# Expert groups by batches of 576 tokens in pieces of 288, in place of tiles of 384

## What was changed

From expert group 1 on, the unit is a batch of 576 tokens, whose up products are formed as eight pieces (four slices by two halves of 288 tokens) that go round through banks 5 to 7. An even batch writes four blocks of down products (banks 0 to 3), and its last 64 tokens are kept in the hidden tiles; the odd batch after it writes five, the first of them (bank 4) from these 64 tokens and its own first 64. The four weight products of a half group are formed in one even batch, one ahead of each slice, in bank 4. The four rows of the next group's weights are split in batch 1. Of the 18 blocks that are turned, eight rather than twelve are turned in the last expert group, and four, three and three in the first three feed-forward tiles.

```diff
-FIRST_TURN_TILE = 2
-EARLY_TURNS = 3 * (TILES - FIRST_TURN_TILE)
-FFN_TURNS = 3
+EARLY_TURNS = 2 * WIDE_BLOCKS
+FFN_TURNS = (WIDE_BLOCKS, REST_BLOCKS, REST_BLOCKS)
+PIECE = SEQ // 2
+MAIN_BLOCKS = SEQ // P
+TAIL = SEQ - MAIN_BLOCKS * P
+BATCH_UPS = 2 * SLICES
+H_BANKS = 3
...
+def part_columns(batch, piece):
+    if batch % 2 == 0:
+        return [(piece * PIECE, 0, PIECE)]
+    if piece == 0:
+        return [(MAIN_BLOCKS * P + TAIL, 0, TAIL), (0, TAIL, PIECE - TAIL)]
+    return [(PIECE - TAIL, 0, PIECE)]
+
+def batch_blocks(batch):
+    main = [(j, j * P) for j in range(MAIN_BLOCKS)]
+    return main if batch % 2 == 0 else [(MAIN_BLOCKS, MAIN_BLOCKS * P)] + main
...
-        FIRST_H_BANK, H_BANK, WP_LATER_BANK = 6, 3, 7
+        FIRST_H_BANK, H_BANK, WP_LATER_BANK = 6, 5, MAIN_BLOCKS
...
+        def h_bank(n):
+            return H_BANK + n % H_BANKS
...
-                for f in range(SLICES):
-                    pe.wait_ge(h_split, step - SLICES + f + 1)
-                    up(tile, f, bank[:, H_BANK + f, 0:TILE])
-                for f in range(SLICES):
-                    for at_slice, of_group, s, pair in weight_products(group, tile):
-                        if at_slice == f:
-                            pe.wait_ge(wp_split, FIRST_PRODUCTS + 2 * product_index(of_group, s, pair))
-                            pe.wait_ge(row_split, of_group * SLICES + pair + 1)
-                            weight_product(s, pair, bank[:, WP_LATER_BANK, :])
...
-                    pe.wait_ge(h_split, step + f + 1)
-                    for j in range(BLOCKS):
-                        if f == 0:
-                            pe.wait_ge(block_added, blocks - BLOCKS + j + 1)
-                        down(par, f, j)
+                for n in range(BATCH_UPS):
+                    if n >= H_BANKS:
+                        pe.wait_ge(h_split, ups + n - H_BANKS + 1)
+                    f, piece = n // 2, n % 2
+                    up_part(b, f, piece * PIECE, PIECE, bank[:, h_bank(n), 0:PIECE]).then_inc(up_done, 1)
+                pe.wait_ge(block_added, blocks)
+                for f in range(SLICES):
+                    if products:
+                        of_group, s = products
+                        pe.wait_ge(wp_split, FIRST_PRODUCTS + 2 * product_index(of_group, s, f))
+                        pe.wait_ge(row_split, of_group * SLICES + f + 1)
+                        weight_product(s, f, bank[:, WP_LATER_BANK, :])
...
+                    pe.wait_ge(h_split, ups + 2 * f + 2)
...
+                    for at_bank, column in batch_blocks(b):
+                        down(par, f, at_bank, part_hi[f][:, column:column + P], part_lo[f][:, column:column + P])
...
             for group in range(1, MOE_GROUPS):
-                for tile in range(TILES):
-                    for f in range(SLICES):
-                        relu_low(steps_before(group, tile) + f, f, H_BANK + f)
-                    products, turns = weight_products(group, tile), early_turns(group, tile)
-                    for _, of_group, s, pair in products[:1]:
-                        later_low(of_group, s, pair, WP_LATER_BANK)
...
-                    if 1 <= tile <= SLICES:
-                        weight_row_low(group + 1, tile - 1)
-                    for _, of_group, s, pair in products[1:]:
-                        later_low(of_group, s, pair, WP_LATER_BANK)
...
-                    add_tile(group, tile)
+                for b in range(BATCH):
+                    for n in range(BATCH_UPS):
+                        piece_low(group, b, n)
+                    if weight_products(group, b):
+                        of_group, s = weight_products(group, b)
+                        for pair in range(PAIRS):
+                            later_low(of_group, s, pair, WP_LATER_BANK)
+                    for i in early_turns(group, b):
+                        block_low(i)
+                    if b == 1:
+                        for row in range(SLICES):
+                            weight_row_low(group + 1, row)
+                    add_tile(group, b)
```

More of the change, by code:

```diff
@@ L65 @@
 WIDE_H_BANK = (6, 7, 4, 5)
-FIRST_TURN_TILE = 2
-EARLY_TURNS = 3 * (TILES - FIRST_TURN_TILE)
-FFN_TURNS = 3
+EARLY_TURNS = 2 * WIDE_BLOCKS
[3 more added lines that the diff above has]
+TAIL = SEQ - MAIN_BLOCKS * P
+PAIR_BLOCKS = 2 * SEQ // P
+BATCH_UPS = 2 * SLICES
+GROUP_UPS = BATCH * BATCH_UPS
+H_BANKS = 3
 SMALL_H = 2.0 ** -6
@@ L134, in build_program @@
         hb = WIDE * 4
-        hp = TILE * 4
-        part_hi = [sb(f"part_hi{i}", "hidden", i * hp, [P, TILE], F32R) for i in range(SLICES)]
-        part_lo = [sb(f"part_lo{i}", "hidden", (SLICES + i) * hp, [P, TILE], F32R) for i in range(SLICES)]
+        fb = TILE * 4
+        first_hi = [sb(f"first_hi{i}", "hidden", i * fb, [P, TILE], F32R) for i in range(SLICES)]
+        first_lo = [sb(f"first_lo{i}", "hidden", (SLICES + i) * fb, [P, TILE], F32R) for i in range(SLICES)]
+        columns = MAIN_BLOCKS * P + 2 * TAIL
+        part_hi = [sb(f"part_hi{i}", "hidden", i * columns * 4, [P, columns], F32R) for i in range(SLICES)]
+        part_lo = [sb(f"part_lo{i}", "hidden", (SLICES + i) * columns * 4, [P, columns], F32R)
+                   for i in range(SLICES)]
         h_hi = [sb(f"h_hi{i}", "hidden", i * hb, [P, WIDE], F32R) for i in range(SLICES)]
@@ L278, in ffn_steps_before, with ups_before @@
             return (group - MOE_GROUPS) * WIDE_STEPS + tile * SLICES
[L280 to L283, removed]
+        def ups_before(group, batch):
+            return GROUP_STEPS + (group - 1) * GROUP_UPS + batch * BATCH_UPS
+        EXPERT_UPS = ups_before(MOE_GROUPS, 0)
         def first_block(tile):
@@ L288, in first_block, with ffn_blocks_before, blocks_before @@
             return tile * WIDE_BLOCKS
[L290 to L293, removed]
+        def ffn_blocks_before(group, tile):
+            return group * ALL_BLOCKS + first_block(tile)
+        def blocks_before(group, batch):
+            return group * ALL_BLOCKS + batch // 2 * PAIR_BLOCKS + batch % 2 * MAIN_BLOCKS
         def x_part(tile, width, low, kd):
@@ L306, in x_block, with turns_of, weight_products, early_turns @@
             return x_turned[:, start:start + KD * width].rearrange("p (c t) -> p c t", c=KD)[:, :, j * P:(j + 1) * P]
+        def turns_of(tile):
+            start = EARLY_TURNS + sum(FFN_TURNS[:tile])
+            return range(start, start + FFN_TURNS[tile]) if tile < len(FFN_TURNS) else range(0)
         def turn_bank(i):
-            return WP_LATER_BANK if i < EARLY_TURNS else i % 2
+            for tile in range(len(FFN_TURNS)):
+                if i in turns_of(tile):
+                    return i - turns_of(tile)[0]
+            return WP_LATER_BANK if i < PAIRS else h_bank(BATCH_UPS - H_BANKS)
+        def h_bank(n):
+            return H_BANK + n % H_BANKS
         def up_half(group):
             return group % 2 if group >= MOE_GROUPS else 0
[L314 to L326, removed]
+        def weight_products(group, batch):
+            if batch == 0:
+                return group, 1
+            if batch == 2 and not (isinstance(group, int) and group + 1 == MOE_GROUPS):
+                return group + 1, 0
+            return None
+        def early_turns(group, batch):
+            if isinstance(group, int) and group + 1 == MOE_GROUPS and batch >= 2:
+                return range(PAIRS * (batch - 2), PAIRS * (batch - 1))
+            return range(0)
         block = ctx.enter_context(nc.Block())
@@ L388, in _ @@
             for t in range(WIDE_TILES):
-                sp.wait_ge(block_added, blocks_before(GROUPS - 1, t + 1))
+                sp.wait_ge(block_added, ffn_blocks_before(GROUPS - 1, t + 1))
                 sp.dma_start(out[:, WIDE_BLOCKS * t:WIDE_BLOCKS * (t + 1), :],
@@ L392, in _ @@
             for i in range(WIDE_TILES * WIDE_BLOCKS, ALL_BLOCKS):
-                sp.wait_ge(block_added, blocks_before(GROUPS - 1, 0) + i + 1)
+                sp.wait_ge(block_added, ffn_blocks_before(GROUPS - 1, 0) + i + 1)
                 sp.dma_start(out[:, i, :], acc[:, i, :]).then_inc(stored, 16)
@@ L545, in _, with up_part, down @@
             turn_a1(1)
-            def up(tile, f, to):
[L548 to L557, removed]
+            def up_part(b, f, first, width, dest):
+                tokens = slice(first, first + width)
+                for g in range(KEY_TILES):
+                    w_hi, w_lo = wp_hi[b][:, g, f * P:(f + 1) * P], wp_lo[b][:, g, f * P:(f + 1) * P]
+                    nc.tensor.matmul(dest, w_hi, a2_hi[b][:, g, tokens], start=(g == 0), stop=False)
+                    nc.tensor.matmul(dest, w_hi, a2_lo[b][:, g, tokens], start=False, stop=False)
+                    mm = nc.tensor.matmul(dest, w_lo, a2_hi[b][:, g, tokens], start=False,
+                                          stop=(g == KEY_TILES - 1))
+                return mm
+            def up(tile, f, to):
+                for b, first, width, column in pieces(tile):
```

(175 more changed lines are left out.)

## What the kernel has to compute

```python
p_packed = sm_attn(p, k, v)                 # 32 packed rows per head
out = sm_attn(q, p_packed, p_packed)        # 4 batches, 8 heads, 576 tokens, head size 64
x = out.transpose(0, 2, 1, 3).reshape(2304, 512)
y = 0
for e in range(4):                          # F = 1024
    h = np.maximum(x @ w1[e], 0.0)
    y += pn[:, e:e + 1] * (h @ w2[e])       # pn: normalised domain probabilities
h = y @ w_in                                # 512 x 2048
g = h - np.tanh(h)
return g @ w_out
```

## The kernel as it stood

| | before |
|---|---|
| median of three runs | 1146.23 us |
| the profiled execution's own time | 1145.64 us |
| its span | 1143.8 us |
| granted TensorE clock, mean | 0.993 |
| TensorE matmul, busy | 1117.2 us (98%) |
| VectorE, busy | 709.0 us (62%) |
| ScalarE, busy | 420.5 us (37%) |
| chain that ended last, TensorE's share | 93% |
| high part of a hidden slice, 384 columns, ScalarE (L803) | 491 ns |
| low part of a hidden slice, 384 columns, VectorE (L1086) | 557 ns |
| TensorE busy from 374 to 450 us, an expert stretch | 76.0 us of 76.0 |

### Its profile

The page is one execution under the profiler, slowest core; times in us unless marked ns, Lnnn a source line. Parts: engine busy times, 40 slices in busy tenths (PEclk is TensorE's granted clock), DMA queues, the critical chain, the costliest instruction groups (busy, mean ns, idle before and its releaser), DMA issues.

```text
span 1143.8 us, 14601 instructions
## 1 busy us (share of the span) xinstructions
PE 1117.2 (98%) x5769; PEld 957.9 (84%) x5769; DVE 709.0 (62%) x1229; ACT 420.5 (37%) x795; POOL 1.6 (0%) x7
## 2 busy tenths in 40 slices
PE   7698999999999999999999999999999999999998
PEld 5476688888888888888888888888888888888887
DVE  6756855455455555545454555478877786877666
ACT  3222333233232333333332333245454444545343
POOL 0000000000000000000000000000000000000000
PEclk9898999999999999999999999999999999999999
DMA  9321010100101101101101001000000100000011
GB/s 365 128 84 42 19 56 19 38 19 31 44 2 38 37 1 37 38 2 38 37 1 56 19 19 38 19 19 19 34 4 19 37 19 19 18 1 1 37 74 56
DMA packets 11905, 45.25 MB, mean 40 GB/s; under 512 B 1344, under 2 KB 1344, under 8 KB 10432
## 3 DMA queue, kind: packets, MB, share of 16 engines
q1 hardware_dynamic: 11840, 44.34, 10.9%
HBM read 39.62 MB, written 4.72 MB: 39 GB/s over the span
## 4 chain that ended last, share of the span: by engine, by line
PE 93%; DVE 5%; issue 1%; ACT 1%; DVEq 0%
PE bank L564 11%; PE bank L566 11%; PE bank L565 11%; PE bank L554 6%; PE bank L556 6%; PE bank L555 6%; PE bank L658 6%; PE bank L656 6%; PE bank L665 6%; PE bank L657 6%; PE bank L667 6%; PE bank L666 6%; PE bank L491 1%; PE bank L492 1%; PE bank L493 1%; PE bank L447 1%
## 5 line engine op out<-in xcount | busy, mean ns | idle before, releaser
L564 PE MATMUL bank<-down_hi,part_hi 128*128 128x512 f32 x576 | 227.8, 396 | 1.6 <-DVE acc L1096 1.6
L566 PE MATMUL bank<-down_hi,part_lo 128*128 128x512 f32 x576 | 226.1, 393 | 0.0
L565 PE MATMUL bank<-down_lo,part_hi 128*128 128x512 f32 x576 | 225.9, 392 | 0.0
L803 ACT ACTIVATE part_hi<-bank 128x384 fp32r<-128x384 f32 x192 | 94.2, 491 | 321.6 <-PE bank L556 321.5
L1086 DVE SCALAR_TENSOR_TENSOR part_lo<-bank,part_hi 128x384 fp32r<-128x384 f32 x192 | 106.9, 557 | 125.6 <-ACT part_hi L803 125.5
L554 PE MATMUL bank<-a_hi,wp_hi 128*128 128x384 f32 (+1 forms) x512 | 157.6, 308 | 6.8 <-issue 3.6
L556 PE MATMUL bank<-a_hi,wp_lo 128*128 128x384 f32 (+1 forms) x512 | 156.7, 306 | 0.0
L555 PE MATMUL bank<-a_lo,wp_hi 128*128 128x384 f32 (+1 forms) x512 | 156.4, 305 | 0.0
L1002 DVE TENSOR_TENSOR wp_lo<-bank,wp_hi 64x512 fp32r<-64x512 f32 x112 | 77.1, 689 | 101.1 <-ACT wp_hi L763 99.3
L564 PEld LDWEIGHTS bank<-down_hi,part_hi 128*128 128x128 f32 x576 | 109.0, 189 | 26.7 <-issue 3.3
L566 PEld LDWEIGHTS bank<-down_hi,part_lo 128*128 128x128 f32 x576 | 108.8, 189 | 23.2
(11 more groups left out here) (100 smaller groups left out, 1444.7 us busy)
## 6 DMA issues: line engine op xcount, KB each, us to landing
stage<-weights SPq DMA_DIRECT2D x44, 512.0 KB, 3.3
qT<-q_t SPq DMA_DIRECT2D x4, 1152.0 KB, 8.1
vS<-v_s SPq DMA_DIRECT2D x4, 1024.0 KB, 6.2
kT<-k_t SPq DMA_DIRECT2D x3, 1152.0 KB, 5.5
out<-acc SPq DMA_DIRECT2D x3, 1024.0 KB, 4.3
raw_rows<-weights SPq DMA_DIRECT2D x4, 512.0 KB, 10.3
out<-acc SPq DMA_DIRECT2D x6, 256.0 KB, 2.2
kT<-k_t SPq DMA_DIRECT2D x2, 576.0 KB, 4.8
```

What stands on the lines that cost most here:

```text
L564: nc.tensor.matmul(to, s_hi, w_hi, start=(f == 0), stop=False)
L565: nc.tensor.matmul(to, s_hi, w_lo, start=False, stop=False)
L566: mm = nc.tensor.matmul(to, s_lo, w_hi, start=False, stop=(f == SLICES - 1))
```

## Timing with the edit

New time over old: 1.0107, so slower.

The changed kernel takes 1158.2 us (median of four runs, 1157.14 to 1160.41), the kernel before 1146.28 us beside it: a ratio of 1.0107, with a 95% interval of 1.0095 to 1.0119. It is slower by about 12 us.

The account below looks back on a forecast made before the run. The prediction took TensorE to bound the kernel in the expert groups. From 1146 us, minus 12 for cheaper pieces, plus 23 for waits in 13 even batches and 1.5 for turned blocks, it forecast about 1158.5 us, between 1146 and 1167.

Parts of the forecast that it names:

- The saving: matmuls of 288 columns at 133 ns, 12 us in all: Expert groups' up products: 32 pieces of six 288-column matmuls take 25.6 us a group, not 27.3; 12 us gained over seven groups.
- Each later product waits 0.2 us for the bank, 0.5 us a batch: Even batches: weight products share bank 4, free after 3.08 us but wanted after 2.95; each later one waits about 0.2 us.
- The fourth piece waits 1.3 us: Batch after an even one: VectorE, late from last product and four additions, delays the fourth piece about 1.3 us.
- Nothing to wait for after odd batches: Batches after odd ones: no weight product stands in the way, so no wait was seen.
- Four turned blocks in the first feed-forward tile cost 1.5 us: First feed-forward tile: four turned blocks rather than two may cost 1.5 us.
- The other way out, 1135 us if the banks came free in time: Three-bank ring and bank 4 free in time, VectorE's chain being shorter; the 12 us remain, 1135 us; chance of faster 0.14.

## Review

### Why the prediction came out right

The forecast was 1158.5 us, and 1158.2 was measured. The main cause of the loss is that TensorE waits because of the weight products: four of them in an even batch, one behind the other in a single bank and the last just before the batch ends, cost about 26 us in 13 such batches, more than the 13 us that the new pieces save. With a second bank for the products and the last of them formed one slice earlier, the pieces left as they are, both waits are gone and the kernel takes 1131.12 us, 27.1 us less than the changed kernel and 14.8 less than the kernel before.

- **The saving: matmuls of 288 columns at 133 ns, 12 us in all.** Right. The prediction drew a line through the spacings at 384 and 512 columns; six matmuls of 288 took 0.79 us. A group's up products fell from 27.4 to 25.5 us (tiles of 4.18 and 5.34 us before, batches of 6.37 after), which is 7 x 1.9 = 13.4 us.
- **Each later product waits 0.2 us for the bank, 0.5 us a batch.** The prediction set 3.08 us, from the start of a product's last matmul to the end of its low part, against the 2.95 us after which TensorE wants the bank again. That is 0.13 us, or 0.4 us a batch, and it rounded up. The mechanism was right, the size too small: a batch lost 1.14 us in nine of the 13 cases and 0.93 in four, from the first product to the batch's end (14.75 and 14.54 us, against 13.61 with a second bank). That is 14.0 us and not 6.5, and giving the products a second bank alone brought back 14.3 (1143.94 us). The 3.08 us held: 3.09 were measured in the changed kernel (393.50 to 396.59 us). What the sum missed comes behind it: the next product starts some 0.05 us after the low part's end, and behind such a wait its second matmul comes 0.34 us after the first and not 0.23, 0.11 us more each time. In nine batches the wait was 0.07 us longer still, for which the profile names no releaser; it went with the second bank too, but why it is there stays open. The Trainium skill's page "TensorE: Matmul & The Clock Gate", section "Architectural detail: the array is 16× 32×32, not 1× 128×128", says that TensorE can pull a weight load ahead of matmuls that are still running. The trace fits that: in a stream of downs a weight load starts 0.23 us ahead of its matmul (388.47 and 388.70 us), behind the wait both start together (389.17 us). That this makes the 0.11 us, no run shows by itself.
- **The fourth piece waits 1.3 us.** With three banks for the pieces, the fourth piece of an odd batch needs the first one's low part, and VectorE comes to that late, from the last product's low part and the four additions. Right in its cause, somewhat too large (the prediction's own figures, 0.13 + 2.8 + 0.6 - 2.4, give 1.1 us): the up products of such a batch took 7.31 us where 6.37 would do, 0.94 us, and 12.2 us in all where the prediction had 17. The four additions lasted 2.63 us from the last product's low part on, not 2.8, and the first low piece, in its two parts, 0.44 and not 0.6. The cause was shown from two sides: with the last product moved up behind the third, and two banks for the products, the wait was gone although the pieces kept three banks (6.36 us); with a fourth bank for the fourth piece and VectorE as late as before, the kernel took 1147.57 us, 10.6 us less than as changed.
- **Nothing to wait for after odd batches.** Right: there VectorE was idle before the first low piece, and even batches' up products took 6.36 or 6.37 us, and 6.46 in two of the 14.
- **Four turned blocks in the first feed-forward tile cost 1.5 us.** The cost came, but a saving beside it was left out. The three tiles' turns became 1.74 us longer (1.66, 1.23 and 1.22 us between the up products, against 0.79 each). But four turns fewer in the last expert group, each some 0.47 us there before (0.35 us, and 0.12 us more in the downs behind it), give as much back, 1.9 us. It was a move, and the net is about nothing.
- **The other way out, 1135 us if the banks came free in time.** The banks did not come free in time, but the size was about right: without the two waits the kernel took 1131.12 us.

Summed: -13.4 + 14.0 + 12.2 is 12.8 us, and 12 were measured; the prediction had -12 + 23 + 1.5. That its total is within 0.3 us is luck: the product waits came out 7.5 us larger and the fourth piece's 5 us smaller, and without the rounding of the two waits its own figures add up to about 1155 us. The measured parts sum to about 1 us more than the measured loss. That was not followed up; in the two profiled executions 0.7 us lie ahead of the changed groups, the first of which begins at 165.09 us instead of 165.82.

The Trainium skill's page "Perfetto Trace Analysis", section "Matmuls" under "Optimizing Tensor Performance", advises letting independent groups of matmuls rotate through different PSUM banks, so that emptying one overlaps the next. These runs agree: four products through one bank instead of two cost 14.3 us.

### What to carry to other kernels

When a small product goes through one bank several times, add up the whole way from the start of its last matmul to the bank being free (here 3.09 us) and set it against TensorE's work until the bank is wanted again (2.95 us, that matmul included). To be 0.14 us short looks harmless, but with the restart each product lost 0.31 to 0.38 us, 39 times. Where an engine does its work in program order, ask what its last task before a change of stage holds back: VectorE was only 62% busy, and still one late product delayed additions, then a hidden piece, then TensorE. A deeper ring bridged most of such a lateness (the up products took 6.52 us for 7.31), and placing the late task earlier, here together with a second bank for the products, removed it (6.36 us).

### What the runs showed of the hardware

The spacing of matmuls with a new weight load for each was 227 ns at 512 columns, 173 at 384 and 133 at 288, all on one line; at 192 columns it was 111 ns, above the 93 at which that line would stand. So 12 matmuls of 192 take as long as 10 of 288. A matmul that follows a wait of TensorE takes 0.10 to 0.11 us longer until the next can start, seen both at the products (0.34 us for 0.23) and at the fourth piece (0.23 us for 0.13).
